# A three-stage attention and gated-MLP kernel: the last eight q/k tiles half by half, three loads on ScalarE's queue, and one weight split moved from GpSimd to VectorE

## The chip, the cores and the metric

The kernel runs on one core of one Trainium2 chip. The metric is the device time of one execution in microseconds; lower is better. Engine names: TensorE (PE in the profile) multiplies matrices, VectorE (DVE), ScalarE (ACT) and GpSimd (POOL) work element by element, and SyncE (SP) only issues DMA transfers. ScalarE can issue them too (ACTq).

## The reference

```python
qn = q / (norm of q over the 6016 rows + 1e-6)      # q, k, v: 6016 x 256, float32
kn = k / (norm of k over the 6016 rows + 1e-6)
s  = kn.T @ qn / tau                                # 256 x 256
a  = softmax(s, last axis)
x  = v @ a                                          # 6016 x 256
xn = x / rms(x) * rms_g                             # rms over the 256 columns
x  = (silu(xn @ w_gate) * (xn @ w_val)) @ w_out     # 256 -> 1536 -> 256
y  = (sigmoid(x @ w2_gate) * (x @ w2_val)) @ w2_out # 256 -> 1536 -> 256
```

## The kernel before

Every large product after the raw `k.T @ q` is made in three multiplications: each float32 operand is split into a rounded high part (`_hi`) and the rest (`_lo = raw - hi`), and hi by hi, hi by lo and lo by hi are summed. ScalarE rounds (`round_weight`, `vt_high`), and VectorE or GpSimd subtracts (`low_weight`, `vt_low`).

The program has a prologue and a steady part. **The prologue** loads q and k in 17 chunks (1 tile of 128 rows, then 5 chunks of 2 tiles, 7 of 4, 4 of 2; 47 tiles in all) into six slots. For each tile TensorE adds two raw products, one for each half of k's columns, `raw(.., c, ..)` with c = 0 and 1, in PSUM banks `RAW[0]` and `RAW[1]` (line 962). ScalarE squares each chunk (383), and VectorE sums the squares (581), folds them (584) and turns the first block of v (553). TensorE then sums over the partitions (`column_norms`, 949). The chain of small steps behind it is: VectorE copies the four sums (688), GpSimd takes the root (332), VectorE adds 1e-6 (693), inverts (695) and scales by tau (697), TensorE spreads the inverse norms over a row (`spread_columns`, 928), ScalarE copies that row (440), and VectorE makes the scores of half 0 (`score(0)`, 705, 709). The exponents (430), the division (436), `a_low` (723), and the same for half 1 follow.

**The late tiles.** The tiles of the last `LATE` chunks are not multiplied half after half within a tile. TensorE does half 0 of some, then the norms, the rest of half 0, two matmuls of half 1, the spread, and the rest of half 1, so that it has work while the small chain runs. Then `keep_warm(4)` runs four dummy matmuls, and `first_x` makes x of block 0 from the two halves of `a`, each as soon as it is there.

**The steady part** runs 12 blocks of up to 512 rows through both layers, 12 tiles of 128 hidden columns (J = 12) a layer: gate and value products (863 to 865), the activation, the product, its split, and the down product (1036 to 1038). For block 0 the weights of layer 1 come in three groups (`g1`, `v1`, `o1`, each 0 to 2), whose splits are put between other work: the first few ahead of the tiles, the others behind the tiles that `SPLIT_IN_TILE` names. TensorE waits for them by counting `w_lo_done`. Before the change the split of (`g1`, 0) is GpSimd's (335), with a semaphore of its own, `w_lo_first`, and that of (`g1`, 1) is VectorE's, ahead of the two products by the inverse root (751) with which tiles 0 and 1 of block 0 begin. Those wait for TensorE's `spread_rms` (928 too).

SyncE issues all loads in one order: the q and k chunks (each waits for its slot to be multiplied and squared), block 0 of v, weights, tau and rms_g, more weights, block 1 of v (which waits for block 0 to be turned), the rest of the weights.

Of the kernel before, what the change touches and what calls it, by code (L numbers as in the profile page):

```python
# [23 lines left out]
F32 = mybir.dt.float32  # L24
F32R = mybir.dt.float32r
I32 = mybir.dt.int32
ALU = mybir.AluOpType
# [7 lines left out]
QK_TILES = 4  # L35
QK_SLOTS = 6
LATE = 3
GROUPS = 3
# [3 lines left out]
def build(nc, q, k, v, tau, rms_g, w1_gate, w1_val, w1_out, w2_gate, w2_val, w2_out, out):  # L42
# [4 lines left out]
    JG = J // GROUPS  # L47
# [7 lines left out]

    sizes = [1] + [2] * 5 + [QK_TILES] * ((TILES - 19) // QK_TILES) + [2] * (LATE + 1)
    assert sum(sizes) == TILES
# [42 lines left out]
    with ExitStack() as ctx:  # L100
# [79 lines left out]
        w_hi_done, w_lo_done, w_lo2_done = sem("w_hi_done"), sem("w_lo_done"), sem("w_lo2_done")  # L180
        w_lo_first = sem("w_lo_first")
        o2_copied = sem("o2_copied")
# [30 lines left out]
        ROUND_IN_TILE = {1: ("o1", 1), 3: ("g1", 2), 4: ("v1", 2), 5: ("o1", 2)}  # L213
        SPLIT_IN_TILE = {1: ("v1", 1), 4: ("o1", 1), 5: ("g1", 2), 6: ("v1", 2), 7: ("o1", 2)}
        SPLITS_2 = [(w, g) for g in range(GROUPS) for w in W[3:]]
# [32 lines left out]
        block = ctx.enter_context(nc.Block())  # L248


        def store_last(eng, quarters):
# [6 lines left out]
        def _(sp):  # L258
# [24 lines left out]
            for i, slot, t0, n in chunks:  # L283
                if i >= QK_SLOTS:
                    sp.wait_ge(qk_multiplied, i - QK_SLOTS + 1)
                    sp.wait_ge(qk_squared, i - QK_SLOTS + 1)
                for part, src in enumerate((q_tiles, k_tiles)):
                    sp.dma_start(qk[:, slot, part, 0:n * C].rearrange("p (t c) -> p t c", c=C),  # L288
                                 src[:, t0:t0 + n, :]).then_inc(qk_loaded[slot], 16)
            load_v(0)  # L290
# [29 lines left out]
        def _(pool):  # L320
# [12 lines left out]

            pool.wait_ge(w_hi_done, 1)
            nc.gpsimd.tensor_tensor(group(w_lo, "g1", 0), group(w_raw, "g1", 0), group(w_hi, "g1", 0).bitcast(F32),
                                    ALU.subtract).then_inc(w_lo_first, 1)

            def inverse_rms(b):
# [23 lines left out]
        def _(act):  # L362
# [9 lines left out]
            def vt_high(b, c, dst):  # L372
# [4 lines left out]
                nc.scalar.activation(dst[0][:, c, 0:w], x_raw[:, c, 0:w], ACT.Copy).then_inc(vt_hi_done, 1)  # L377

            for i, slot, t0, n in chunks:
                act.wait_ge(qk_loaded[slot], 32 * (i // QK_SLOTS + 1))  # L380
                if i >= 2:
                    act.wait_ge(qk_summed, sums_through(i - 2))
                nc.scalar.activation(sq_qk[:, i % 2, :, 0:n * C], qk[:, slot, :, 0:n * C], ACT.Square)\
                  .then_inc(qk_squared, 1)
# [157 lines left out]
        def _(dve):  # L542
# [147 lines left out]
            nc.vector.reciprocal(inv_tau, tau_c[:, :]).then_inc(soft_step, 1)  # L690
            vt_low(0, 0, x2)
            dve.wait_ge(norm_ready, 1)
            nc.vector.tensor_scalar(norm_e, norm, 1e-6, None, ALU.add).then_inc(soft_step, 1)  # L693
# [3 lines left out]
            nc.vector.tensor_scalar(k_scale, inv[:, 2:4], inv_tau, None, ALU.mult).then_inc(soft_step, 1)  # L697
            vt_low(0, 1, x2)
            dve.wait_ge(soft_step, 4)
# [46 lines left out]
            low_weight("o1", 0)  # L746
            low_weight("g1", 1)
            dve.wait_ge(rinv_spread, 1)
# [105 lines left out]
        def _(pe):  # L854
# [43 lines left out]
            def first_up():  # L898

                pe.wait_ge(w_lo_first, 1)  # L900
                pe.wait_ge(w_lo_done, 1)
                for c in range(CC):
# [81 lines left out]
            pe.wait_ge(const_ready, 4)  # L984
            late_raw(0, late, late + 3)
            column_norms()
            late_raw(0, late + 3, TILES).then_inc(raw_done, 1)
            late_raw(1, late, late + 2)
# [3 lines left out]
            pe.wait_ge(w_hi_done, 1)  # L992
            keep_warm(4)
            first_x()
# [16 lines left out]
            def down(layer, b, j):  # L1011

                T, w = (seq1(b) if layer == "1" else seq2(b)) * J + j, width(b)
                if layer == "1" and isinstance(b, int) and b == 0 and j % JG == 0:
                    pe.wait_ge(w_lo_done, SPLITS_1.index(("o1", j // JG)))
                pe.wait_ge(lo_done, T + 1)
                if j == 0:

                    if layer == "1":
                        if isinstance(b, int) and b == 1:  # L1020
                            pe.wait_ge(y1_copied, CC)
                        elif not (isinstance(b, int) and b == 0):
                            pe.wait_ge(y2_turned, (b - 1) * CC)
                    elif isinstance(b, int) and b == BLOCKS - 1:
                        pe.wait_ge(y2_turned, b * CC)
                    else:
                        pe.wait_ge(y1_copied, (b + 2) * CC)
                for d in range(CC):
                    mm = down_half(layer, j, d, w)
                mm.then_inc(down_done, 1)  # L1030
# [15 lines left out]
            class Walk:  # L1046
# [18 lines left out]
                def layer1(self, b):  # L1065
# [7 lines left out]
                    for j in range(J):  # L1073
                        if first and j in (JG, 2 * JG):
                            pe.wait_ge(w_lo_done, SPLITS_1.index(("v1", j // JG)))
                        self.step("1", b, j, xs)
# [58 lines left out]
```

## Time and profile before

| | us |
|---|---|
| median of 3 runs (lowest, highest) | 1250.15 (1250.1, 1250.83) |
| the profiled execution: its own time | 1249.35 |
| its span | 1247.5 |
| TensorE busy | 1236.6 (99%) |
| VectorE busy | 685.3 (55%) |
| ScalarE busy | 457.2 (37%) |
| GpSimd busy | 33.7 (3%) |
| mean granted TensorE clock | 1.00 of full |

The profiled execution is 0.80 us faster than the median of the runs; 1.85 us of its time lie outside its span. TensorE's busy time and the span differ by 10.9 us, so the reader should look for the places where TensorE stands still and for what it then waits. Times in the views count from the span's start. An instruction's row gives its start and its length; neighbouring instructions of one engine overlap by about 0.1 us, since the next one is already being read while the last one drains.

### The profile page before, as it was taken

What the parts mean: (1) busy time and instruction counts of PE and PEld (TensorE: products, weight loads), DVE (VectorE), ACT (ScalarE), POOL (GpSimd) and SP (SyncE); (2) the same over time, 40 slices, a digit from 0 to 9 for tenths busy, and PEclk for the clock granted to TensorE, in tenths of its full rate; (3) what the DMA queues carried; (4) which work ended last, traced back from release to release, by engine and by line L of the source; (5) the groups of instructions that cost most, each with busy time, mean ns of one, the idle gap of its engine ahead of it and who ended that gap; (6) DMA issues with size and microseconds to landing.
All of it is one profiled execution on the core that took longest, in us unless ns stands there. A gap on an engine that the chain in (4) does not pass through costs nothing.

```text
span 1247.5 us, 15548 instructions
## 1 busy us (share of the span) xinstructions
PE 1236.6 (99%) x5574; PEld 1038.3 (83%) x5574; DVE 685.3 (55%) x1140; ACT 457.2 (37%) x744; POOL 33.7 (3%) x26
## 2 busy tenths in 40 slices
PE   9999999999999999999999999999999999999998
PEld 8788888888888888888888888888888888889888
DVE  6887654555545554555555455555455555546343
ACT  6654533333333333333333333333333333333332
POOL 0101600000000000000000000000000000000000
PEclk9999999999999999999999999999999999999999
DMA  9930000100100100100010010010010000000000
GB/s 354 298 99 1 1 1 9 35 0 8 34 0 8 34 0 8 29 5 2 7 34 0 8 34 0 8 34 0 8 34 0 8 10 20 1 7 17 1 17 13
DMA packets 63186, 37.01 MB, mean 30 GB/s; under 512 B 51384, under 2 KB 54840, under 8 KB 63160
## 3 DMA queue, kind: packets, MB, share of 16 engines
q1 hardware_dynamic: 62360, 36.47, 10.3%
q8 instruction: 16, 0.26, 0.1%
q10 hardware_dynamic: 800, 0.20, 0.1%
q14 instruction: 10, 0.08, 0.0%
HBM read 30.48 MB, written 6.18 MB: 29 GB/s over the span
## 4 chain that ended last, share of the span: by engine, by line
PE 97%; DVE 1%; ACT 1%; DMA 0%; issue 0%; SPq 0%; POOL 0%; DVEq 0%; ACTq 0%; POOLq 0%
PE ps L863 21%; PE ps L864 21%; PE ps L865 21%; PE ps L1037 10%; PE ps L1038 10%; PE ps L1036 10%; PE ps L962 3%; DMA qk<-in_k 0%; PE ps L880 0%; DVE small L693 0%; SPq L288 0%; PE ps L928 0%; DVE xs_lo L737 0%; POOL small L332 0%; ACT L452 0%
## 5 line engine op out<-in xcount | busy, mean ns | idle before, releaser
L796 DVE TENSOR_TENSOR h<-ps,h 128x512 f32<-128x512 f32 (+1 forms) x276 | 187.7, 680 | 249.2 <-PE ps L865 236.6
L490 ACT ACTIVATE h_hi<-h 128x512 fp32r<-128x512 f32 (+1 forms) x276 | 171.5, 622 | 363.2 <-DVE h L796 361.6
L485 ACT ACTIVATE h<-ps 128x512 f32<-128x512 f32 (+1 forms) x276 | 162.2, 588 | 329.1 <-PE ps L865 317.5
L801 DVE TENSOR_TENSOR h_lo<-h,h_hi 128x512 fp32r<-128x512 f32 (+1 forms) x276 | 187.8, 680 | 139.0 <-ACT h_hi L490 137.2
L1038 PE MATMUL ps<-h_hi,w_lo_o 128*128 128x512 f32 (+1 forms) x576 | 221.6, 385 | 0.0
L1036 PE MATMUL ps<-h_hi,w_hi_o 128*128 128x512 f32 (+1 forms) x576 | 221.5, 385 | 0.0
L1037 PE MATMUL ps<-h_lo,w_hi_o 128*128 128x512 f32 (+1 forms) x576 | 221.5, 385 | 0.0
L792 DVE TENSOR_TENSOR h<-ps,h 128x512 f32<-128x512 f32 (+1 forms) x132 | 89.7, 679 | 138.6 <-ACT h L485 138.6
L1036 PEld LDWEIGHTS ps<-h_hi,w_hi_o 128*128 128x128 f32 x576 | 108.1, 188 | 20.7
L1037 PEld LDWEIGHTS ps<-h_lo,w_hi_o 128*128 128x128 f32 x576 | 108.1, 188 | 20.5
L1038 PEld LDWEIGHTS ps<-h_hi,w_lo_o 128*128 128x128 f32 x576 | 108.1, 188 | 20.5
L863 PE MATMUL ps<-xs_hi,w_hi_g 128*128 128x512 f32 (+1 forms) x310 | 118.4, 382 | 1.0 <-DVE h L774 1.0
L865 PE MATMUL ps<-xs_hi,w_lo_g 128*128 128x512 f32 (+1 forms) x310 | 118.0, 381 | 0.0
L864 PE MATMUL ps<-xs_lo,w_hi_g 128*128 128x512 f32 (+1 forms) x310 | 118.0, 381 | 0.0
L863 PE MATMUL ps<-xs_hi,w_hi_v 128*128 128x512 f32 (+1 forms) x310 | 118.0, 381 | 0.0
L865 PE MATMUL ps<-xs_hi,w_lo_v 128*128 128x512 f32 (+1 forms) x310 | 118.0, 381 | 0.0
L864 PE MATMUL ps<-xs_lo,w_hi_v 128*128 128x512 f32 (+1 forms) x310 | 118.0, 380 | 0.0
L865 PE MATMUL ps<-x_hi,w_lo_g 128*128 128x512 f32 x264 | 102.8, 389 | 0.0
L864 PE MATMUL ps<-x_lo,w_hi_g 128*128 128x512 f32 x264 | 102.7, 389 | 0.0
L864 PE MATMUL ps<-x_lo,w_hi_v 128*128 128x512 f32 x264 | 102.7, 389 | 0.0
L865 PE MATMUL ps<-x_hi,w_lo_v 128*128 128x512 f32 x264 | 102.7, 389 | 0.0
L863 PE MATMUL ps<-x_hi,w_hi_v 128*128 128x512 f32 x264 | 102.7, 389 | 0.0
(143 smaller groups left out, 1342.4 us busy)
## 6 DMA issues: line engine op xcount, KB each, us to landing
v_in<-in_v SPq DMA_DIRECT2D x44, 128.0 KB, 3.0
out<-out_sb SPq DMA_DIRECT2D x44, 128.0 KB, 2.4
qk<-in_q SPq DMA_DIRECT2D x7, 512.0 KB, 9.2
qk<-in_k SPq DMA_DIRECT2D x7, 512.0 KB, 10.3
w_raw_g<-in_moe_w_gate SPq DMA_DIRECT2D x6, 512.0 KB, 8.0
w_raw_v<-in_moe_w_val SPq DMA_DIRECT2D x6, 512.0 KB, 9.0
w_raw_o<-in_moe_w_out SPq DMA_DIRECT2D x6, 512.0 KB, 10.4
qk<-in_q SPq DMA_DIRECT2D x9, 256.0 KB, 4.9
```

What stands on the lines that cost most here:

```text
L485: nc.scalar.activation(h[:, slot, 0:w], ps[:, GATE[slot], 0:w], ACT.Sigmoid).then_inc(sig_done, 1)
L490: nc.scalar.activation(h_hi[:, part, 0:w], h[:, slot, 0:w], ACT.Copy).then_inc(hi_done, 1)
L792: nc.vector.tensor_tensor(h[:, slot, 0:w], ps[:, GATE[slot], 0:w], h[:, slot, 0:w], ALU.mult).then_inc(gated_done, 1)
L796: nc.vector.tensor_tensor(h[:, slot, 0:w], ps[:, VALUE[slot], 0:w], h[:, slot, 0:w], ALU.mult).then_inc(h_done, 1)
L801: nc.vector.tensor_tensor(h_lo[:, part, 0:w], h[:, slot, 0:w], h_hi[:, part, 0:w].bitcast(F32), ALU.subtract).then_inc(lo_done, 1)
L863: nc.tensor.matmul(dst, s_hi, m_hi, start=(n == 0), stop=False)
L864: nc.tensor.matmul(dst, s_hi, m_lo, start=False, stop=False)
L865: mm = nc.tensor.matmul(dst, s_lo, m_hi, start=False, stop=(n == last))
L962: return nc.tensor.matmul(ps[:, RAW[c], 0:C], alternate(qk[:, slot, 1, t * C:(t + 1) * C], c), qk[:, slot, 0, t * C:(t + 1) * C], start=(t ...
L1036: nc.tensor.matmul(dst, hi, h_hi[:, part, 0:w], start=(j == 0), stop=False)
L1037: nc.tensor.matmul(dst, hi, h_lo[:, part, 0:w], start=False, stop=False)
L1038: return nc.tensor.matmul(dst, lo, h_hi[:, part, 0:w], start=False, stop=(j == J - 1))
```

## The change

The last four chunks (eight tiles, `LATE = 4`) are now taken half by half instead of the last three (six tiles); the sizes of the chunks stay as they were. Five matmuls of half 0 go ahead of the norms instead of three (`NORMS_BEHIND = 5`). The loads of k's first three chunks are issued by ScalarE (`K_BY_ACT = 3`), ahead of everything else that it does. GpSimd no longer splits (`g1`, 0): VectorE does it, between the small steps and `score(0)`, and both `vt_low` of block 0 now stand ahead of the step that waits for the root. The split of (`g1`, 1) moves behind tile 0. `w_lo_first` is gone, and the counts of `w_lo_done` go up by one. `keep_warm` runs two matmuls instead of four.

```diff
-LATE = 3
+LATE = 4
+NORMS_BEHIND = 5
+K_BY_ACT = 3
...
-        SPLIT_IN_TILE = {1: ("v1", 1), 4: ("o1", 1), 5: ("g1", 2), 6: ("v1", 2), 7: ("o1", 2)}
+        SPLIT_IN_TILE = {0: ("g1", 1), 1: ("v1", 1), 4: ("o1", 1), 5: ("g1", 2), 6: ("v1", 2), 7: ("o1", 2)}
...
-                for part, src in enumerate((q_tiles, k_tiles)):
-                    sp.dma_start(qk[:, slot, part, 0:n * C].rearrange("p (t c) -> p t c", c=C),
-                                 src[:, t0:t0 + n, :]).then_inc(qk_loaded[slot], 16)
+                load_part(sp, q_tiles, 0, slot, t0, n)
+                if i >= K_BY_ACT:
+                    load_part(sp, k_tiles, 1, slot, t0, n)
...
-            pool.wait_ge(w_hi_done, 1)
-            nc.gpsimd.tensor_tensor(group(w_lo, "g1", 0), group(w_raw, "g1", 0), group(w_hi, "g1", 0).bitcast(F32),
-                                    ALU.subtract).then_inc(w_lo_first, 1)
...
+            for i, slot, t0, n in chunks[:K_BY_ACT]:
+                load_part(act, k_tiles, 1, slot, t0, n)
...
             vt_low(0, 0, x2)
+            vt_low(0, 1, x2)
             dve.wait_ge(norm_ready, 1)
...
-            vt_low(0, 1, x2)
+            low_weight("g1", 0)
...
-            low_weight("g1", 1)
...
-                pe.wait_ge(w_lo_first, 1)
-                pe.wait_ge(w_lo_done, 1)
+                pe.wait_ge(w_lo_done, 2)
...
-            late_raw(0, late, late + 3)
+            late_raw(0, late, late + NORMS_BEHIND)
             column_norms()
-            late_raw(0, late + 3, TILES).then_inc(raw_done, 1)
+            late_raw(0, late + NORMS_BEHIND, TILES).then_inc(raw_done, 1)
...
-            keep_warm(4)
+            keep_warm(2)
```

On TensorE, from the program's start to the first matmul of `first_x`, there stands in the kernel before (L958 is the warm-up, L962 the raw products, L949 the norms, L928 the spread, L940 `keep_warm`):

```order
L958 MATMUL ps<-ones 128x128 x5
L962 MATMUL ps<-qk 128x256 x85
L949 MATMUL ps<-ones,sum_sq 128x1 x4
L962 MATMUL ps<-qk 128x256 x5
L928 MATMUL ps<-ident,small 128x128 x2
L962 MATMUL ps<-qk 128x256 x4
L940 MATMUL ps<-w_hi_g 128x512 x4
L880 MATMUL ps<-x_hi,a_hi 128x512
```

In the changed kernel the same stretch is (its lines are numbered 3 higher, `first_x` 4 higher):

```order
L961 MATMUL ps<-ones 128x128 x5
L965 MATMUL ps<-qk 128x256 x83
L952 MATMUL ps<-ones,sum_sq 128x1 x4
L965 MATMUL ps<-qk 128x256 x5
L931 MATMUL ps<-ident,small 128x128 x2
L965 MATMUL ps<-qk 128x256 x6
L943 MATMUL ps<-w_hi_g 128x512 x2
L884 MATMUL ps<-x_hi,a_hi 128x512
```

Two raw products have moved from ahead of the norms to behind the spread, and two dummy matmuls are gone.

On VectorE, from the two turns of v's block 0 to the scores of half 0, there stands before (`x_lo` is what `vt_low` writes, `small` holds the norms):

```order
L553 STREAM_TRANSPOSE x_raw<-v_in 128x512 x2
L688 COPY small<-ps 128x4
L690 RECIPROCAL small<-tau_c 128x1
L571 TENSOR_TENSOR x_lo<-x_raw,x_hi 128x512
L693 TENSOR_SCALAR small<-small 128x4
L695 RECIPROCAL small<-small 128x4
L697 TENSOR_SCALAR small<-small 128x2
L571 TENSOR_TENSOR x_lo<-x_raw,x_hi 128x512
L705 SCALAR_TENSOR_TENSOR y<-ps,small,y 128x256
```

In the changed kernel the same stretch of VectorE is:

```order
L557 STREAM_TRANSPOSE x_raw<-v_in 128x512 x2
L692 COPY small<-ps 128x4
L694 RECIPROCAL small<-tau_c 128x1
L575 TENSOR_TENSOR x_lo<-x_raw,x_hi 128x512 x2
L698 TENSOR_SCALAR small<-small 128x4
L700 RECIPROCAL small<-small 128x4
L702 TENSOR_SCALAR small<-small 128x2
L550 TENSOR_TENSOR w_lo_g<-w_raw_g,w_hi_g 128x2x512
L710 SCALAR_TENSOR_TENSOR y<-ps,small,y 128x256
```

The second `vt_low` stands ahead of the small steps, and the weight split takes its place behind them.

Further on in VectorE's order, around the first two products by the inverse root (`h<-h,ps`), there stands before:

```order
L546 TENSOR_TENSOR w_lo_o<-w_raw_o,w_hi_o 128x1024
L546 TENSOR_TENSOR w_lo_g<-w_raw_g,w_hi_g 128x2x512
L751 TENSOR_TENSOR h<-h,ps 128x512 x2
L770 TENSOR_TENSOR h<-h,root 128x512
L774 TENSOR_TENSOR h<-ps,h 128x512
L757 TENSOR_TENSOR h_lo<-h,h_hi 128x512
```

In the changed kernel there stands at this place:

```order
L550 TENSOR_TENSOR w_lo_o<-w_raw_o,w_hi_o 128x1024
L755 TENSOR_TENSOR h<-h,ps 128x512 x2
L774 TENSOR_TENSOR h<-h,root 128x512
L778 TENSOR_TENSOR h<-ps,h 128x512
L550 TENSOR_TENSOR w_lo_g<-w_raw_g,w_hi_g 128x2x512
L761 TENSOR_TENSOR h_lo<-h,h_hi 128x512
```

The split of (`g1`, 1) has moved from ahead of the two products to behind tile 0's last product, ahead of tile 0's `h_lo`.

## Rows read from the trace of the kernel before

**Rows 1.** Waits of TensorE over the whole span: total, times, longest

```profile
PE ps L928 <- DVE small L695: 2.1, 1, 2.1
...
PE ps L863 <- DVE h L774: 1.0, 1, 1.0
PE ps L962 <- DMA qk<-in_k: 1.0, 2, 0.7
```

**Rows 2.** Timeline of TensorE, first 67 us: start, length, work, idle before

```profile
6.03 2.00 PE L962 MATMUL ps<-qk 128*128 128x256 f32 x8 [0.66 <-DMA qk<-in_k]
8.35 34.38 PE L962 MATMUL ps<-qk 128*128 128x256 f32 x158 [0.33 <-DMA qk<-in_k]
42.57 0.97 PE L949 MATMUL ps<-ones,sum_sq 128*128 128x1 f32 x8
43.40 2.41 PE L962 MATMUL ps<-qk 128*128 128x256 f32 x10
47.89 0.71 PE L928 MATMUL ps<-ident,small 128*128 128x128 f32 x4 [2.08 <-DVE small L695]
48.44 1.90 PE L962 MATMUL ps<-qk 128*128 128x256 f32 x8
...
51.77 0.47 PE L880 MATMUL ps<-x_hi,a_hi 128*128 128x512 f32 x1 [0.51 <-ACT a_hi L436]
...
62.11 1.05 PE L928 MATMUL ps<-ident,small 128*128 128x128 f32 x8
...
66.95 0.50 PE L863 MATMUL ps<-xs_hi,w_hi_g 128*128 128x512 f32 x1 [1.04 <-DVE h L774]
```

**Rows 3.** Timeline of VectorE, 41 to 87 us, same columns

```profile
41.32 1.30 DVE L553 STREAM_TRANSPOSE x_raw<-v_in 128x512 f32<-128x512 f32 x2
43.58 0.16 DVE L688 COPY small<-ps 128x4 f32<-128x4 f32 x1 [0.96 <-PE ps L949]
...
43.73 0.67 DVE L571 TENSOR_TENSOR x_lo<-x_raw,x_hi 128x512 fp32r<-128x512 f32 x1
45.32 2.30 DVE L693 TENSOR_SCALAR small<-small 128x4 f32<-128x4 f32 x1 [0.92 <-POOL small L332]
...
48.01 0.68 DVE L571 TENSOR_TENSOR x_lo<-x_raw,x_hi 128x512 fp32r<-128x512 f32 x1
49.12 0.48 DVE L705 SCALAR_TENSOR_TENSOR y<-ps,small,y 128x256 f32<-128x256 f32 x1 [0.43 <-issue]
...
51.00 0.47 DVE L705 SCALAR_TENSOR_TENSOR y<-ps,small,y 128x256 f32<-128x256 f32 x1
...
56.89 0.70 DVE L553 STREAM_TRANSPOSE x_raw<-v_in 128x512 f32<-128x512 f32 x1
...
62.57 1.23 DVE L546 TENSOR_TENSOR w_lo_g<-w_raw_g,w_hi_g 128x1024 fp32r<-128x1024 f32 x1 [0.20 <-ACT w_hi_g L370]
63.71 1.28 DVE L751 TENSOR_TENSOR h<-h,ps 128x512 f32<-128x512 f32 x2
...
86.61 0.68 DVE L757 TENSOR_TENSOR h_lo<-h,h_hi 128x512 fp32r<-128x512 f32 x1
```

**Rows 4.** Timeline of GpSimd, 43 to 87 us

```profile
43.89 1.39 POOL L332 TENSOR_TENSOR small<-small,halves 128x4 f32<-128x4 f32 x1 [41.51 <-DVE small L688]
45.26 2.33 POOL L335 TENSOR_TENSOR w_lo_g<-w_raw_g,w_hi_g 128x1024 fp32r<-128x1024 f32 x1
...
85.99 1.01 POOL L341 TENSOR_TENSOR small<-small,halves 128x4 f32<-128x4 f32 x1 [24.76 <-DVE small L593]
```

**Rows 5.** SyncE's issue of tau and of v's last quarter for block 1

```profile
37.62 0.47 SPq L293 DMA_DIRECT2D tau_c<-in_tau  x1
...
46.10 2.99 SPq L266 DMA_DIRECT2D v_in<-in_v  x1
```

**Rows 6.** Those two transfers: KB, us from issue to landing

```profile
tau_c<-in_tau SPq DMA_DIRECT2D x1, 0.5 KB, 5.5
...
v_in<-in_v SPq DMA_DIRECT2D x1, 128.0 KB, 7.8
```

**Rows 7.** Timeline of ScalarE: the square of chunk 6

```profile
15.12 1.91 ACT L383 ACTIVATE sq_qk<-qk 128x2048 f32<-128x2048 f32 x1 [1.49 <-DMA qk<-in_k]
```

More of the change, by code:

```diff
@@ L53, in build @@
     assert CC == 2 and N % P == 0 and 0 < TAIL and FULL >= 4 and J % 6 == 0
-    sizes = [1] + [2] * 5 + [QK_TILES] * ((TILES - 19) // QK_TILES) + [2] * (LATE + 1)
+    sizes = [1] + [2] * 5 + [QK_TILES] * ((TILES - 19) // QK_TILES) + [2] * LATE
     assert sum(sizes) == TILES
@@ L180, in build @@
         w_hi_done, w_lo_done, w_lo2_done = sem("w_hi_done"), sem("w_lo_done"), sem("w_lo2_done")
-        w_lo_first = sem("w_lo_first")
         o2_copied = sem("o2_copied")
@@ L248, in build, with load_part @@
         block = ctx.enter_context(nc.Block())
+        def load_part(eng, src, part, slot, t0, n):
+            eng.dma_start(qk[:, slot, part, 0:n * C].rearrange("p (t c) -> p t c", c=C),
+                          src[:, t0:t0 + n, :]).then_inc(qk_loaded[slot], 16)
         def store_last(eng, quarters):
@@ L1014, in down @@
                 if layer == "1" and isinstance(b, int) and b == 0 and j % JG == 0:
-                    pe.wait_ge(w_lo_done, SPLITS_1.index(("o1", j // JG)))
+                    pe.wait_ge(w_lo_done, SPLITS_1.index(("o1", j // JG)) + 1)
                 pe.wait_ge(lo_done, T + 1)
@@ L1074, in layer1 @@
                         if first and j in (JG, 2 * JG):
-                            pe.wait_ge(w_lo_done, SPLITS_1.index(("v1", j // JG)))
+                            pe.wait_ge(w_lo_done, SPLITS_1.index(("v1", j // JG)) + 1)
                         self.step("1", b, j, xs)
```

## The prediction

> **What bounds the kernel now.** TensorE is busy for 1236.6 of 1247.5 us, so I first read its waits over the whole span. Only a few entries count, and all lie in the first 67 us: 2.1 us for the inverse norms, 1.0 us for VectorE's product of tile 0, 1.0 us for two loads of k [rows 1]. Behind that TensorE streams without a gap to the end, and the change adds no work to it there. So the question is how much earlier the stream of block 0 starts.
>
> The timelines then give the prologue as three stretches. (a) To 42.57 us TensorE runs raw products, with two waits for k (0.66 and 0.33 us). From 8.35 it is steady: 158 records are 79 products in 34.38 us, 0.435 us each [rows 2]. (b) From the norms at 42.57 everything hangs on the small steps. VectorE adds 1e-6 to four numbers in 2.30 us [rows 3]. GpSimd splits `g1` beside it, 45.26 to 47.59, and the addition ends at 47.62 [rows 3, 4]. TensorE finishes its five late products at 45.81 and stands 2.08 us until 47.89 [rows 2]. (c) At 63.71 VectorE starts the products by the inverse root, directly behind the split of (`g1`, 1) (62.57, 1.23 us), while the spread that they need was done at 63.16; tile 2 of TensorE then waits 1.04 us [rows 2, 3].
>
> **The change, part by part.**
>
> *The addition.* Its own length is that of the copy beside it, about 0.16 us [rows 3]; 2.15 of the 2.30 us are the wait for GpSimd's split. That no longer runs, so the 2.15 us go. The row shows a 128x4 addition that ends 0.03 us after GpSimd's instruction. The Trainium skill ("SBUF — State Buffer", SBUF: two separate sides) says that VectorE and GpSimd share one port pair as an exclusive lock, so that the loser waits for the winner's whole instruction; the row agrees. The same rule speaks against the change: a `vt_low` has two SBUF inputs and now stands beside GpSimd's root, which by the rule it would hold up, or be held up by. Here the trace is milder: `h_lo` at 86.61, with two SBUF inputs, ran its normal 0.68 us inside the root of 85.99 to 87.00 [rows 3, 4]. The root took 1.39 us at 43.89, where a `vt_low` had started 0.16 us ahead of it, and 1.01 us with no such instruction under way at its start. I count no loss, and keep up to 0.9 us for a rival.
>
> *Two products moved behind the spread.* The norms come 2 x 0.435 = 0.87 us earlier, if the folded squares are there. The turn of v follows the fold and starts at 41.32 [rows 3]; the fold ends at about 41.4. The norms would start at 41.70: covered by 0.3 us.
>
> *The second `vt_low` moved ahead.* VectorE needs tau for the step ahead of it, and tau lands at 37.62 + 5.5 = 43.12 [rows 5, 6]. The copy would now be at 43.58 - 0.87 = 42.71, so VectorE waits for tau instead. From there: reciprocal 0.15, two `vt_low` at 0.6 to 0.68 each (they overlap by a little), so the addition can start at about 44.55. By GpSimd's root it could start at 45.32 - 0.87 = 44.45. So the addition ends at 44.70 in place of 47.62: 2.92 us earlier. Without the wait for tau it would be 3.02, so this new wait costs 0.10.
>
> *The split of (`g1`, 0) on VectorE.* Of old, the second `vt_low` started 0.39 us behind the end of the addition (48.01 against 47.62) and the scores 1.50 us behind it (49.12). Now a 1.22 us split begins at +0.39 and frees VectorE at +1.52, while the path over TensorE's spread and ScalarE's copy gives +1.50. A tie: 0.02 us lost. The scores of half 0 come at 46.22, 2.90 us earlier.
>
> *Half 1 has six products behind the spread.* The spread starts at 44.97; the products begin 0.55 later and four take 1.90 [rows 2], so six take 2.77 and end at 48.29. The scores of half 1 are wanted 1.88 us behind those of half 0 (51.00 against 49.12) [rows 3], at 48.10. So 0.2 us is given back, and the chain of half 1 carries it on to `first_x` and to everything behind: 2.7 us remain. TensorE's idle time at the norms mostly vanishes.
>
> *`keep_warm(2)`.* TensorE waited 0.51 us for `a_hi` at 51.77 behind the four [rows 2]. The two extra products take 0.87 and the two dropped ones gave about 0.5, so nothing stands in front of `first_x`; worth 0. The granted clock is 1.00 through this stretch, even after the idle 2.08 us, and there is now less idle time than that.
>
> *Block 1 of v.* Its last quarter is issued at 46.10 and lands 7.8 later, at 53.9 [rows 5, 6]; VectorE wants it at 56.89 [rows 3]. Its issue waits for the turn of block 0, which the norms don't move. With everything 2.7 us earlier VectorE wants it at 54.2: still covered, by 0.3 us. If the opening brings g more, both sides move by about g.
>
> *The split of (`g1`, 1) behind tile 0.* The products by the inverse root can start at 63.2 (the spread's end) in place of 63.71 in the old clock: 0.5 us. Behind it the 1.22 us split delays tile 0's `h_lo` and tile 1's product by some 0.6 us against the gain; TensorE needs the first only after a whole tile of 12 matmuls (2.9 us), so that is hidden. TensorE's wait at 66.95 falls from 1.04 to about 0.5.
>
> *The opening.* SyncE no longer issues three k loads at 0.4 to 0.5 us each, and ScalarE issues them at once, so chunks 1 and 2 can land earlier. TensorE's two waits, 0.66 and 0.33 us, bound what the opening gives: 0 to 1.0 us. There is a second stop. Chunk 6 is taken by ScalarE at 15.12 as soon as it has landed [rows 7], and TensorE comes to it at 8.35 + 16 x 0.435 = 15.31. So only 0.2 us can be won unless chunk 6 lands earlier too; and the same holds for VectorE's squares, which follow the loads. Chunk 6 is issued behind twelve transfers of the same queue, now nine, and the transfer engines had gaps in the opening, so I expect part of it. I take g = 0.5, the middle of the bounds. ScalarE's first square comes later by its three issues, but the wait of chunk 1 hides that.
>
> The Trainium skill ("DMA: Bandwidth & Descriptors", Issuing engines are not separate DMA queues) says that transfers issued by two engines run on the same 16 transfer engines, and that only the issuing time is saved. By that alone g would be near 0; no run of the kernel before shows it.
>
> **The sum.** 2.7 + 0.5 (the split behind tile 0) + 0.5 (g) = 3.7 us. Against the profiled execution: 1249.35 - 3.7 = 1245.65. The median of the runs shown lies 0.80 above it, so the median after should be 1250.15 - 3.7 = 1246.4.
>
> **The rivals.**
>
> *The opening gives nothing* (g = 0), since the loads are bound by the transfer engines and chunk 6 stops TensorE: 3.2 us, 1246.9. For it: chunk 6's 0.2 us. Against it: both early waits are for k, whose issue is late.
>
> *The root and the two `vt_low` hold each other up.* The price is up to 0.9 us, as far as the root's 1.01 us would have to wait for the second `vt_low`: 1247.3 with g = 0.5. For it: 1.39 against 1.01 us. Against it: the normal 0.68 us at 86.61.
>
> *Block 1 of v becomes the wait.* If its last quarter lands no earlier, or up to 1 us later than 53.9, VectorE's squares of x wait and TensorE's sum behind them: 0.2 to 1.2 us, about 1247.0. For it: the cover is only 0.3 us.
>
> *The addition stays long.* If the 2.30 us are not GpSimd's, that part of the change doesn't do what it says and 2.15 us fall out of the sum: 3.7 - 2.15 = 1.55, 1248.6. Against it: the two ends, 0.03 us apart.
>
> *Slower.* A load of k on ScalarE's queue lands late, since it is that queue's first use, and TensorE's stream from chunk 2 on moves with it one for one. It landed at about 8.3 before. To turn 3.7 us into a loss of more than 2.5 it must land after 14.5; at 15 the time would be 1253.2. Nothing in the trace speaks for so long a delay.
>
> **How the numbers follow.** About 0.2% (2.5 us, so 1247.65 and 1252.65) is what a measurement of this kernel can tell from no change. Chances: the forecast 0.52; the opening gives nothing 0.16 (still faster by over 0.2%); the root 0.08 and v 0.10 (both close to the bound, two thirds of each under it); the addition stays long 0.08 (within 0.2%); slower 0.03; something else within 0.2% 0.03. That makes faster 0.79, same 0.17, slower 0.04. The range: at best g = 1.0 and nothing given back (2.9 + 0.5 + 1.0 = 4.4, 1245.7) less 0.5 us for the spread between runs, 1245.2; at worst g = 0 with the root or v at its full price, 3.2 - 1.2 = 2.0, 1248.1, and 0.5 for the runs, 1248.6.
>
> **What would show it.** Right: the addition takes about 0.16 us; TensorE has no wait of 2 us ahead of the spread; VectorE's reciprocal of tau starts when tau lands; the scores of half 0 start near 45.8 us; the wait at tile 2 is about 0.5 us. Wrong: a longer root, a VectorE wait ahead of the turn of block 1, a TensorE wait at chunk 6, a late chunk 0 on ScalarE's queue, or a fall of the granted clock somewhere in the first 70 us.

## The result and the profile after

The changed kernel takes 1245.78 us in the median (8 runs, 1244.97 to 1246.28), the kernel before 1250.12 us (8 runs, 1248.83 to 1251.26) beside it. The ratio is 0.9967, with a 95% interval of 0.9958 to 0.9976: 4.3 us less. Run again later, beside other kernels, it gave 1246.02 us against 1249.52 us, ratio 0.9970 (0.9959 to 0.9982): 3.5 us. The forecast was 3.7 us, to 1246.4.

The profiled execution of the changed kernel took 1245.01 us with a span of 1243.2 us. Three windows show where the 4.3 us between the two spans lie: to the first matmul of the norms, from there to tile 2 of block 0, and the rest. The columns are length, TensorE's busy time (records), its granted clock, the transfer engines' share and GB/s. First the kernel before:

```profile
0.00:42.57 42.57, 40.45 (x181) 1.00 0.91 327
42.57:66.95 24.38, 20.32 (x99) 1.00 1.08 333
66.95:1247.50 1180.55, 1175.87 (x5296) 1.00 0.06 13
```

The changed kernel, cut at the same two instructions:

```profile
0.00:40.55 40.55, 39.28 (x176) 1.00 0.94 343
40.55:62.64 22.09, 20.79 (x101) 1.00 0.99 292
62.64:1243.20 1180.56, 1175.84 (x5296) 1.00 0.06 14
```

From tile 2 on nothing has changed, to 0.01 us. 2.02 us are won ahead of the norms and 2.29 behind them. TensorE's timeline in the changed kernel, to set against [rows 2]:

```profile
3.77 36.95 PE L965 MATMUL ps<-qk 128*128 128x256 f32 x166
40.55 0.97 PE L952 MATMUL ps<-ones,sum_sq 128*128 128x1 f32 x8
...
44.15 0.71 PE L931 MATMUL ps<-ident,small 128*128 128x128 f32 x4 [0.36 <-DVE small L700]
44.70 2.76 PE L965 MATMUL ps<-qk 128*128 128x256 f32 x12
...
62.64 0.50 PE L867 MATMUL ps<-xs_hi,w_hi_g 128*128 128x512 f32 x1 [0.20 <-DVE h L778]
```

The raw products run without a gap, the wait ahead of the spread is 0.36 us instead of 2.08, and the wait at tile 2 is 0.20 instead of 1.04. VectorE's timeline, against [rows 3]:

```profile
41.56 0.16 DVE L692 COPY small<-ps 128x4 f32<-128x4 f32 x1
42.45 0.16 DVE L694 RECIPROCAL small<-tau_c 128x1 f32<-128x1 f32 x1 [0.73 <-DMA tau_c<-in_tau]
42.53 1.28 DVE L575 TENSOR_TENSOR x_lo<-x_raw,x_hi 128x512 fp32r<-128x512 f32 x2
43.72 0.17 DVE L698 TENSOR_SCALAR small<-small 128x4 f32<-128x4 f32 x1
...
44.27 1.22 DVE L550 TENSOR_TENSOR w_lo_g<-w_raw_g,w_hi_g 128x1024 fp32r<-128x1024 f32 x1
45.40 0.48 DVE L710 SCALAR_TENSOR_TENSOR y<-ps,small,y 128x256 f32<-128x256 f32 x1
...
47.50 0.48 DVE L710 SCALAR_TENSOR_TENSOR y<-ps,small,y 128x256 f32<-128x256 f32 x1
...
53.41 0.70 DVE L557 STREAM_TRANSPOSE x_raw<-v_in 128x512 f32<-128x512 f32 x1
...
59.72 1.28 DVE L755 TENSOR_TENSOR h<-h,ps 128x512 f32<-128x512 f32 x2 [0.83 <-PE ps L931]
```

The addition is 0.17 us long. The new limit is the load of tau. The chain that ended last runs through it:

```profile
36.62 5.81 DMA tau_c<-in_tau
42.43 0.02 issue
42.45 0.16 DVE small L694
42.61 1.19 DVE x_lo L575 x2
43.80 0.09 DVE small L698
```

The 2.29 us behind the norms, stage by stage (starts of the named instructions, us):

| from - to | before | after | difference |
|---|---|---|---|
| norms - copy | 1.01 | 1.01 | 0 |
| copy - addition | 1.74 | 2.16 | +0.42 |
| addition - scores of half 0 | 3.80 | 1.68 | -2.12 |
| scores of half 0 - of half 1 | 1.88 | 2.10 | +0.22 |
| scores of half 1 - TensorE's sum of squares | 7.45 | 7.45 | 0 |
| sum of squares - tile 2 | 8.50 | 7.69 | -0.81 |

### The profile page after: what moved, and what is told of

It reads as the page before. It is cut to its first block, busy times and chain, and to the rows that moved or that the text cites. A ratio compares the mean times of both kernels' runs of the same rounds, so it can differ in the third digit from the quotient of the medians.

```text
span 1243.2 us, 15544 instructions
## 1 busy us (share of the span) xinstructions
PE 1235.9 (99%) x5572; PEld 1038.0 (83%) x5572; DVE 684.3 (55%) x1141; ACT 457.1 (37%) x744; POOL 31.0 (2%) x25
## 4 chain that ended last, share of the span: by engine, by line
PE 97%; ACT 1%; DMA 1%; DVE 1%; SPq 0%; issue 0%; DVEq 0%
PE ps L867 21%; PE ps L869 21%; PE ps L868 21%; PE ps L1039 10%; PE ps L1041 10%; PE ps L1040 10%; PE ps L965 2%; DMA tau_c<-in_tau 0%; DMA qk<-in_k 0%; SPq L272 0%; PE ps L931 0%; DVE xs_lo L742 0%; ACT L456 0%; PE ps L884 0%; DVE x_lo L575 0%; DVE out_sb L569 0%
```

## The experiments

Each kernel was profiled once and timed beside the kernel before on the same chip. In all of them the stretch from tile 2 to the end is 1180.5 to 1180.7 us, so the profiles are compared in the prologue.

**1. The opening alone.** The kernel before, with k's first three loads by ScalarE.

```diff
-                for part, src in enumerate((q_tiles, k_tiles)):
-                    sp.dma_start(...)
+                load_part(sp, q_tiles, 0, slot, t0, n)
+                if i >= K_BY_ACT:
+                    load_part(sp, k_tiles, 1, slot, t0, n)
...
+            for i, slot, t0, n in chunks[:K_BY_ACT]:
+                load_part(act, k_tiles, 1, slot, t0, n)
```

> The kernel before with one part of the change: ScalarE issues the first three loads of k. Theory A (the opening alone gives the 1.15 us by which TensorE reaches the norms earlier beyond the 0.87 of the two moved products): the norms start near 41.4 us instead of 42.57, the norms' addition still takes about 2.3 us, and everything behind keeps its distances, so the time is about 1.1 us shorter (ratio 0.9991). Rival B (the gain of the opening comes only together with the other parts, or TensorE is stopped at chunk 6): the norms start at 42.3 us or later and the time moves by under 0.3 us.

Measured: 1248.96 us against 1249.47, ratio 0.9994 (0.9985 to 1.0003), so 0.5 us less by the medians and 0.7 by the ratio, not told apart from nothing. The norms start at 42.39 us: 0.18 earlier than in the kernel before, which is rival B's sign. The profiled execution is the slowest of the eleven (1250.09 us) and shows something not expected. TensorE's idle time ahead of the spread was 2.24 us, and the eight records behind it took 3.58 us in place of 1.90:

```profile
47.87 0.71 PE L936 MATMUL ps<-ident,small 128*128 128x128 f32 x4 [2.24 <-DVE small L703]
48.42 3.58 PE L970 MATMUL ps<-qk 128*128 128x256 f32 x8
```

TensorE's windows of this run show a granted clock near the lower level (0.5 is 1.2 GHz of 2.4) in these 4 us:

```profile
48.00:50.00 2.00, 2.00 (x8) 0.61 1.32 198
50.00:52.00 2.00, 2.00 (x6) 0.53 1.32 165
```

One gain of this edit lies far behind the norms. TensorE's wait at tile 2 is 0.69 us instead of 1.04: ScalarE's square root of tile 0 (`root`) begins 0.77 us behind the start of VectorE's first product by the inverse root (64.77), in the kernel before 1.10 us behind it (63.71 [rows 3]). First the kernel before, then this one:

```profile
64.81 0.63 ACT L466 ACTIVATE root<-h 128x512 f32<-128x512 f32 x1 [0.84 <-DVE h L751]
65.54 0.63 ACT L474 ACTIVATE root<-h 128x512 f32<-128x512 f32 x1 [0.52 <-DVE h L759]
```

**2. The split alone.** The kernel before, with the split of (`g1`, 0) on VectorE and both `vt_low` ahead of the addition.

```diff
-            nc.gpsimd.tensor_tensor(group(w_lo, "g1", 0), ...).then_inc(w_lo_first, 1)
...
             vt_low(0, 0, x2)
+            vt_low(0, 1, x2)
             dve.wait_ge(norm_ready, 1)
...
-            vt_low(0, 1, x2)
+            low_weight("g1", 0)
```

> The kernel before with the split of (g1, 0) on VectorE and both vt_low ahead of the addition; the opening, the late tiles, keep_warm and the place of (g1, 1) as before. Theory A (the 2.30 us of the addition are the wait for GpSimd's split): the addition takes 0.17 us, the scores of half 0 start at 47.0 instead of 49.12 us, and the time is about 2.1 us shorter (ratio 0.9983). Rival B (the addition is long by itself or by its neighbours): it stays near 2 us and the time is the same or longer by the 1.2 us of VectorE's new split.

Measured: ratio 0.9983 (0.9974 to 0.9992), 2.1 us less, as theory A has it. The addition takes 0.16 us and the scores start 1.68 us behind its start. TensorE no longer waits ahead of the spread. (The counts of `w_lo_done` go up by one here too.)

**3. The late tiles alone.** The kernel before with `LATE = 4`, five tiles ahead of the norms, `keep_warm(2)`.

```diff
-LATE = 3
+LATE = 4
...
-            late_raw(0, late, late + 3)
+            late_raw(0, late, late + 5)
...
-            keep_warm(4)
+            keep_warm(2)
```

> The kernel before with the eight late tiles, five of them ahead of the norms, and two dummy matmuls. Theory A: the norms start 0.87 us earlier, at 41.70 us, VectorE then waits for tau (landing at 43.1 us) only if its copy is done first; since GpSimd's split still runs beside the addition and begins behind the root, about 0.8 us remain at the spread, 0.2 us are given back at half 1: 0.6 us shorter (ratio 0.9995). Rival B (the dummies were worth something, or the folded squares hold the norms): no gain.

Measured: ratio 0.9999 (0.9990 to 1.0008). The norms start at 41.91 us, 0.66 earlier than in the kernel before, and the spread at 47.38, 0.51 earlier. Part of rival B shows: TensorE waited 0.35 us for the folded squares ahead of the norms, so in this profile they, and not the raw products, held them. In this execution (1250.75 us) the rest of the gain is lost behind the spread:

```profile
47.38 0.71 PE L928 MATMUL ps<-ident,small 128*128 128x128 f32 x4 [2.13 <-DVE small L695]
47.93 4.45 PE L962 MATMUL ps<-qk 128*128 128x256 f32 x12
```

At the full clock twelve records take 2.76 us. Here the granted clock is 0.71 from 48 to 50 us and 0.50 from 50 to 52. GpSimd's split still made TensorE idle for 2.13 us, the clock was low behind it, and now six products instead of four stood there. The runs of this kernel spread from 1246.94 to 1251.39 us, those of the changed kernel from 1244.97 to 1246.28.

**4. GpSimd keeps the split, but later.** One wait more in the kernel before.

```diff
+            pool.wait_ge(soft_step, 4)
             pool.wait_ge(w_hi_done, 1)
             nc.gpsimd.tensor_tensor(group(w_lo, "g1", 0), ...)
```

> The kernel before with one wait more: GpSimd keeps the split of (g1, 0) but begins it behind VectorE's scaling by tau. Nothing else moves. Theory A (the overlap in time with GpSimd's instruction is the whole cause): the addition takes 0.17 us and the time is about 2.1 us shorter, as in the kernel that gives the split to VectorE; GpSimd's split then starts near 46.0 us, and a subtraction of VectorE with two SBUF inputs beside it may be stretched. Rival B (the work on GpSimd has to go away): the 2 us only move to a later instruction of VectorE, and the time stays within 0.5 us of the kernel before.

Measured: ratio 0.9983 (0.9974 to 0.9992), 2.1 us less, the same as with the split on VectorE. VectorE's addition in this kernel:

```profile
46.68 0.17 DVE L694 TENSOR_SCALAR small<-small 128x4 f32<-128x4 f32 x1 [0.92 <-POOL small L332]
```

and GpSimd's two instructions:

```profile
45.22 1.42 POOL L332 TENSOR_TENSOR small<-small,halves 128x4 f32<-128x4 f32 x1 [42.85 <-DVE small L689]
47.40 2.76 POOL L336 TENSOR_TENSOR w_lo_g<-w_raw_g,w_hi_g 128x1024 fp32r<-128x1024 f32 x1 [0.76 <-DVE small L698]
```

So the cause is the meeting of the two instructions, not GpSimd's work as such. This time GpSimd's split was the longer one, 2.76 us against 2.33 [rows 4], with a `vt_low` that had begun 0.17 us ahead of it (47.23) and ran its normal 0.69 us. (The profiled execution, 1248.57 us, is one of the five slower ones of eleven, 1248.29 to 1248.91 against 1246.26 to 1247.11. Its span, 1246.7 us, contains an opening that came 1.3 us later than in the kernel before, and VectorE waited 0.43 us for v's block 1.)

**5. Tau earlier.** The changed kernel, with tau's load issued by ScalarE.

```diff
-            sp.dma_start(tau_c[:, :], tau...).then_inc(tau_loaded, 16)
...
             for i, slot, t0, n in chunks[:K_BY_ACT]:
                 load_part(act, k_tiles, 1, slot, t0, n)
+            act.dma_start(tau_c[:, :], tau...).then_inc(tau_loaded, 16)
```

> The changed kernel with one edit: the load of tau is issued by ScalarE behind its three loads of k instead of by SyncE behind the first two weights. Theory A (tau's landing at 42.43 us is the wait that now ends last at the norms; root and vt_low do not hold each other up): the reciprocal of tau follows the copy at once, the addition starts near 43.0 us instead of 43.72, and the time is 0.7 us shorter. Rival B (GpSimd's root and vt_low share a port: a vt_low under way when the root starts delays it): the root takes 1.4 us instead of 1.02 as it did at 43.89 us in the kernel before, the addition starts near 43.3 us, and the time is 0.4 us shorter. Rival C: the load of tau on ScalarE's queue delays the opening: the norms start later than 40.55 us and nothing is won.

Measured: 1245.98 us, ratio 0.9973 (0.9963 to 0.9983), no gain that can be told. VectorE no longer waits for tau, but GpSimd's root is 1.41 us long, and the addition waits for it:

```profile
43.14 1.41 POOL L336 TENSOR_TENSOR small<-small,halves 128x4 f32<-128x4 f32 x1 [40.77 <-DVE small L692]
```

```profile
44.58 0.17 DVE L698 TENSOR_SCALAR small<-small 128x4 f32<-128x4 f32 x1 [0.31 <-POOL small L336]
```

Copy to addition is 1.75 us: rival B, within 0.01 us, though the 0.4 us that it gave for the whole time don't show. In the changed kernel the wait for tau had kept `vt_low` out of the root's way (the root took 1.02 us there).

**6. All loads of k by SyncE.** The changed kernel with one constant altered.

```diff
-K_BY_ACT = 3
+K_BY_ACT = 0
```

> The changed kernel with all loads of k issued by SyncE again. Theory A (the opening gives 1.15 us at the norms, of which the wait for tau swallows about a half): the norms start at 41.7 us, VectorE's wait for tau shrinks from 0.73 to about 0.3 us, and the time is 0.5 to 0.7 us longer than the changed kernel (about 1246.4). Rival B (the opening is worth its full 1.15 us to the end): 1.15 us longer.

Measured: 1246.44 us, ratio 0.9981 (0.9972 to 0.9990). The norms start at 41.72 us, as expected; VectorE waits 0.17 us for tau, copy to addition is 1.60 us. ScalarE's square root begins 1.11 us behind the first product by the inverse root again, and TensorE waits 0.53 us at tile 2 instead of 0.20. The median is 0.3 to 0.5 us above those of experiments 5 and 8, timed beside it. The mean is 0.8 us above them: five of the eleven runs took 1247.09 to 1248.23 us, while none of the 17 of experiments 5 and 8 took more than 1246.75. The result lies between theory A (0.5 to 0.7) and rival B (1.15) and doesn't decide between them.

**7. Six loads of k by ScalarE.**

```diff
-K_BY_ACT = 3
+K_BY_ACT = 6
```

> The changed kernel with six loads of k issued by ScalarE. Theory A (what the opening gives comes from filling the gaps of the transfer engines, which are full from 3 us on with three loads): no change beyond 0.2 us against the changed kernel; ScalarE's table load and first square come 1.4 us later, near 5.2 us, and VectorE's sums must not end later than the norms. Rival B (more parallel issuing gives more): the norms start before 40.3 us. Rival C (the late first square holds the chain of squares): the norms start later than 40.8 us.

Measured: 1245.99 us, ratio 0.9970 (0.9958 to 0.9982), as with three. The norms start at 41.24 us, so rival B's sign (before 40.3) isn't there. It is later than 40.8, but rival C's reason doesn't hold either: the squares were folded at 40.29. The profiled execution took 1248.33 us, the other five 1245.08 to 1246.22. It shows the rival on block 1 of v at work. VectorE:

```profile
55.19 0.71 DVE L557 STREAM_TRANSPOSE x_raw<-v_in 128x512 f32<-128x512 f32 x1 [1.30 <-DMA v_in<-in_v]
```

and TensorE behind it:

```profile
56.53 1.05 PE L924 MATMUL ps<-ones,scratch 128*128 128x1 f32 x8 [1.01 <-DVE scratch L610]
...
58.30 0.63 PE L867 MATMUL ps<-xs_hi,w_hi_g 128*128 128x512 f32 x1
58.73 0.63 PE L868 MATMUL ps<-xs_lo,w_hi_g 128*128 128x512 f32 x1
```

The wait costs TensorE 1.01 us, and then the matmuls follow each other at 0.43 us instead of 0.23 for some 3 us, with a granted clock of 0.53 from 58 to 60 us. From the sum of squares to tile 2 it takes 9.36 us here and 7.69 in the changed kernel, so the wait and the low clock behind it cost 2.7 us together.

**8. The split of (`g1`, 1) back ahead.** The changed kernel with this place undone.

```diff
-        SPLIT_IN_TILE = {0: ("g1", 1), 1: ...
+        SPLIT_IN_TILE = {1: ...
...
             low_weight("o1", 0)
+            low_weight("g1", 1)
```

> The changed kernel with the split of (g1, 1) back ahead of the first two products by the inverse root. Theory A (that split ends last there): those products start 0.5 us later, TensorE's wait at tile 2 grows from 0.20 to about 0.8 us, and the time is 0.5 us longer. Rival B (ScalarE's rounding or something else holds the same place): no change.

Measured: 1246.17 us, ratio 0.9974 (0.9963 to 0.9984), 0.15 to 0.4 us above the two medians of the changed kernel where theory A gave 0.5. The profile can't decide: v's block 1 came late here too (VectorE waited 0.62 us, TensorE 0.32), which gave VectorE time for the split; the products by the inverse root started 0.04 us behind the spread's end, and the wait at tile 2 is 0.20 us with the split ahead as well. Neither theory is shown.

**9 to 12.** The changed kernel once more (9); SyncE's order with block 1 of v ahead of (`v1`, 1) and (`o1`, 1) (10); three edits at the norms (11); both (12).

```diff
             for w, g in SPLITS_1[2:6]:      # 10 and 12: [2:4]
                 load_weight(w, g)
             load_v(1)
             for w, g in SPLITS_1[6:]:       # 10 and 12: [4:]
```

```diff
+            pool.wait_ge(w_hi_done, 1)      # 11 and 12, with tau's load as in 5
+            pool.wait_ge(vt_lo_done, CC)
+            nc.gpsimd.tensor_tensor(group(w_lo, "g1", 0), ...).then_inc(w_lo_first, 1)
...
-            vt_low(0, 0, x2)
-            vt_low(0, 1, x2)
             dve.wait_ge(norm_ready, 1)
...
-            low_weight("g1", 0)
+            vt_low(0, 0, x2)
+            vt_low(0, 1, x2)
```

> The changed kernel once more, unaltered, as the measure for the three kernels beside it and for what scatters in the prologue from one execution to the next. Expected: median near 1245.8 us; the norms start somewhere between 40.5 and 41.8 us, the addition 1.6 to 2.2 us behind VectorE's copy, VectorE waits for tau, and from tile 2 on the rest of the span is 1180.6 us as in every execution so far. If block 1 of v lands late in this execution, TensorE waits at the sum of squares, as it did in two relatives of this kernel (0.3 and 1.0 us).

> The changed kernel with SyncE's order altered: block 1 of v is loaded ahead of (v1, 1) and (o1, 1) instead of behind them. Theory A (the last quarter of v's block 1 waits behind the weights in the transfer queue and is needed at 53.4 to 54.3 us): it lands at least 1 us earlier than 53 us, no wait of VectorE for v_in and none of TensorE for the sum of squares; the time is the same in an execution where v was in time and up to 1 us shorter where it was not, so 0 to 0.5 us in the median. Rival B (its landing is set by its issue, which waits for the turn of block 0, and by the small packets): no earlier landing. Rival C: (v1, 1) lands too late for ScalarE's rounding at 59.4 us, and the time grows.

> The changed kernel with three edits at the norms: tau is loaded by ScalarE behind k's three loads; both vt_low stand behind the scaling by tau, so that nothing of VectorE with two SBUF inputs is under way when GpSimd's root starts; and GpSimd splits (g1, 0) again, but only behind both vt_low. Theory A (the root is 1.0 us alone and 1.4 us with a vt_low under way, and a long GpSimd instruction hurts only when an instruction that needs the shared port meets it): root 1.02 us, addition 1.33 us behind the copy (2.16 in the changed kernel's profile, 1.60 and 1.88 in two relatives), 0.17 us long; GpSimd's split from about 45 to 47.5 us holds nothing up; the time is 0.3 to 0.6 us shorter than the changed kernel. Rival B (GpSimd's split beside the scores costs again): one of VectorE's small instructions between 45 and 48 us is stretched by up to 2 us, and the time is longer.

> The edits of the two kernels before together. If both theories hold this is the fastest: no wait of VectorE for tau or v_in, addition 1.33 us behind the copy, TensorE without a wait at the sum of squares; median about 1245.2 us, 0.6 us below the changed kernel. If v's landing was not the limit, it equals the kernel with the edits at the norms alone.

| | median us | ratio to before (95%) | norms start | copy - addition | norms - tile 2 |
|---|---|---|---|---|---|
| 9, changed kernel again | 1246.02 | 0.9970 (0.9959 to 0.9982) | 42.17 | 2.01 | 21.94 |
| 10, order of v | 1245.95 | 0.9971 (0.9961 to 0.9981) | 41.61 | 1.95 | 21.93 |
| 11, edits at the norms | 1245.90 | 0.9973 (0.9962 to 0.9983) | 42.17 | 1.38 | 21.48 |
| 12, both | 1245.80 | 0.9971 (0.9959 to 0.9982) | 41.84 | 1.38 | 21.49 |

In 11 the root is 1.02 us again, the addition starts right behind it, and GpSimd's split runs from 46.54 us without stretching anything on VectorE:

```profile
44.56 0.17 DVE L702 TENSOR_SCALAR small<-small 128x4 f32<-128x4 f32 x1 [1.14 <-POOL small L337]
```

From the norms to tile 2 that is 0.46 us less than in 9, as theory A of the edits at the norms has it. In 10 and 12 neither VectorE nor TensorE waits for v. But the medians of all four lie within 0.22 us of each other and their intervals are 2.5 to 2.9 us wide: no version is shown to beat the changed kernel. So three of the four expectations missed in part. In 9 the norms came at 42.17 us, later than the 40.5 to 41.8 expected. In 11 the 0.3 to 0.6 us are in the profile and not in the median. In 12 the median was to be 1245.2 and is 1245.80. Only 10 did what it was to do: v's last quarter landed at 51.67 us (49.23 in 12) and was used at 54.26, and the median stayed as it was.

## Why the prediction was right, point by point

**The addition (2.15 us) was right**, in size and cause. Its length is 0.17 us; the split alone and the postponed split alone both give 2.1 us; the stage from the addition to the scores is 2.12 us shorter. In experiments 2 and 4 TensorE's wait of 2 us at the norms is gone as well, so a gain by a clock that no longer falls there, if there is one, can't be told apart.

**The two moved products (0.87 us) and half 1 (0.2 us given back) fit.** In the kernel with the late tiles alone the norms come 0.66 us earlier and in the one with k all by SyncE 0.85; one profile each, in a start that scatters by more than that (below). The cover of 0.3 us by the folded squares was 0.23 us in the changed kernel (folded at 40.32, norms at 40.55), and was missing in experiment 3, where TensorE waited 0.35 us. Half 1's scores come 2.10 us behind those of half 0, 0.22 more.

**Tau was the right new wait, priced too low.** I reckoned 1.84 us from copy to addition and that tau's landing would follow the norms. It was 2.16 and 2.01 us in the two profiles: tau landed at 42.43 and 43.9 us, 0.64 earlier and 0.8 later than before, while the copy came 2.02 and 0.40 earlier. The term was 0.2 to 0.3 us too small. Sending tau ahead didn't recover it, since then the root and `vt_low` met, the rival that I had given 0.08 and up to 0.9 us (it costs 0.4); separated (experiment 11), both costs are gone.

**The split behind tile 0 (0.5 us) was right, and 0.32 us came with it that the forecast didn't have.** The stage is 0.81 us shorter. 0.49 of that is the earlier start of the products by the inverse root against the sum of squares (59.72 - 54.95 = 4.77 us, before 63.71 - 58.45 = 5.26). With the split ahead, experiments 1 and 2 have 5.27 and 5.26 there; with it behind tile 0, experiments 5, 6, 9 and 10 have 4.75 to 4.81. Experiment 8, which undid this edit alone, decided nothing. The other 0.32 is between these products and tile 2 (2.92 us, before 3.24), and it goes with the loads on ScalarE: it is 3.24 or 3.25 us in all five kernels where SyncE issues every load of k (the kernel before, 2, 3, 4, 6) and 2.91 or 2.92 in all nine where ScalarE issues some (the changed kernel, 1, 5, 7 to 12). Two pairs differ in nothing but this: the kernel before and 1, the changed kernel and 6. The place is ScalarE's square root, which begins 1.10 or 1.11 us behind the first product in the five and 0.77 to 0.79 in the nine. Why loads at the program's start do that 60 us later stays open.

**So the sum behind the norms is right partly by luck.** The wait for tau was priced 0.32 us too low in the first profile, and the 0.32 us at ScalarE's square root, which nobody had forecast, make up for it.

**The opening (g = 0.5) was right in its mean, as far as it can be told, and the first profile flatters it.** There it is 2.02 - 0.87 = 1.15 us, above the 1.0 that I had called its bound, and the trace shows the transfer engines filled (share 1.04 from 4 to 8 us, before 0.93 and 0.87). In the second profile of the same kernel the norms start at 42.17 us, 1.62 later:

```profile
0.00:42.17 42.17, 39.82 (x177) 1.00 0.91 329
42.17:64.11 21.94, 20.80 (x102) 1.00 1.01 294
64.11:1244.70 1180.59, 1175.83 (x5296) 1.00 0.06 14
```

Put on one clock (0.87 us added where the eight late tiles are), the five profiles with k by SyncE have the norms at 42.09 to 43.89 us, mean 42.78, and the five with three loads by ScalarE and tau's load in its old place at 41.42 to 43.04, mean 42.25. The difference, 0.5 us, is no larger than the scatter within either group (1.8 and 1.6 us from first to last); with the four other kernels that load k by ScalarE (5, 7, 11, 12) it is 0.4. Nor do TensorE's waits for k between the first raw product and the norms tell the groups apart: 0 to 1.0 us with SyncE, 0 to 1.8 with ScalarE. So the profiles don't refute the rival that the opening gives nothing at the norms. That ScalarE issues loads of k is worth more than nothing to the end all the same: the 0.32 us at the square root come with it, most of the 0.3 to 0.5 us between the medians of experiment 6 and of 5 and 8. The runs hint at more. Among the kernels without the long addition, 11 of 33 runs with k by SyncE (experiments 2, 4, 6) took over 1 us more than their kernel's median, and 1 of 62 with loads by ScalarE (the changed kernel, 5 and 7 to 12). This was seen only afterwards, in kernels that differ in other parts too, and only one of the 11 has a profile (experiment 4): its norms come at 43.89 us, the latest of all.

**Block 1 of v**: the cover was called 0.3 us. It was 0.44 us in the first profile (landing at 52.97, used at 53.41), 0.1 in the second (54.76 and 54.87), and missing in experiments 4, 7 and 8. The forecast that both sides move with the opening didn't hold: in the changed kernel the first quarter was issued 1.09 us earlier than before (41.56 against 42.65), but the last at 46.16 against 46.10. It was in time because it landed 6.8 us after its issue and not 7.8. The rival is real in some executions; in the median it can't be seen.

So of the sum 2.33 us were forecast behind the norms, and 2.29 and 2.44 were measured, with two parts that cancel. That the two kernels differ by 3.5 to 4.3 us and not by exactly 3.7 leaves room for something the forecast had left out: in its profile TensorE stood idle for 2.08 us at the norms in the kernel before and the clock stayed up, but in experiments 1 and 3 it fell after 2.24 and 2.13 us. That it also falls in some executions of the kernel before would fit, and isn't shown.

Two small slips of the prediction change nothing: its chances add up to 0.80 faster, 0.17 same and 0.03 slower, not 0.79, 0.17 and 0.04; and `h_lo` at 86.61 doesn't lie inside the root of 85.99 to 87.00 but begins in it and ends at 87.29.

## What to carry to other kernels

When a tiny instruction on VectorE takes as long as the GpSimd instruction beside it and ends with it, don't make it faster: see that the two don't meet, by moving either. When a chain is made shorter, look for the smallest loads as well as for the largest; a 512-byte transfer at the end of a queue of weights became the new limit. And where two profiles of one kernel differ in a stage by more than the change is worth, take that stage from several profiles before a gain is put down to it.

## What the runs showed of the hardware that was not expected

TensorE's clock was low behind the norms in some profiles and not in others. After idle times of 2.08 us (kernel before) the granted clock stayed at 1.00; after 2.13 and 2.24 us, in two kernels with the same split on GpSimd, it was 0.50 to 0.71 over the next 2 to 4 us, at a cost of about 1.7 us in each (4.45 against 2.76, 3.58 against 1.90). In experiment 7 an idle time of 1.01 us was followed by such a fall too, some 1.5 us after the work had begun again. (In experiment 3 TensorE had also stood for 0.35 us ahead of the norms.) So the idle time's length alone doesn't decide it.

GpSimd's root of four numbers takes 1.02 us with no VectorE subtraction beside it (experiment 11). Where a subtraction with two SBUF inputs had begun 0 to 0.17 us ahead of it, the root was 1.39 to 1.55 us long, and it ended 0.87 to 0.89 us behind the end of that subtraction in all 19 such cases of the fourteen profiles: it waits the subtraction out. The other way round nothing waits: a subtraction that begins inside the root keeps its 0.67 to 0.69 us, and the root its 1.02. In experiment 2 such a subtraction lies wholly inside (43.71 to 44.38 us, the root 43.41 to 44.43), and in experiment 6 the root was only 0.09 us ahead. The lock that the Trainium skill describes ("SBUF — State Buffer", SBUF: two separate sides) fits the first; that it is held for the whole instruction isn't borne out when the root has it. Beside GpSimd's long split the addition on 128x4 was held to its end, but an addition on 128x1 (48.00 us, 0.15 us long) ran inside the split of experiment 11 (46.54 to 48.93) unhindered.
